# The moving operands of an fp32r product chain, placed 32 bytes further on in SBUF

### What is the reference?

```python
def mab(q, kv):
    s = scale * (q @ kv.T);  s = s - s.max(-1)
    a = exp(s);  a /= a.sum(-1) + 1e-09
    return a @ kv
y = mab(x, mab(inducing, x))                    # 12480 x 128
h = y @ w_in                                    # 12480 x 2048
y = (maximum(h, 0) + alpha * minimum(h, 0)) @ w_out
h = y @ w_in2
out = (h * cos(h)) @ w_out2                     # 12480 x 128
```

### What was edited?

The padding tile ahead of the moving operands grows from 16 to 24 fp32 values in each partition. All tiles allocated after it begin 32 bytes further on: the moving operands of TensorE lie at 32 modulo 256, and so do the other tiles there, which only ScalarE, VectorE, GpSimd and DMAs touch (`turns`, `angle`, `gate`, `a_split`, `a_val`, `a_halves`, `a_turned`, `out_stage`). The weights, which are allocated before it, stay on multiples of 256. No instruction is added, taken away or moved.

```diff
--- before.py
+++ after.py
@@ -117,7 +117,7 @@
             wi2 = sb("wi2", [128, F], F32, early)
             wo2 = sb("wo2", [128, FB, C], F32, early)
             wo1_prod = sb("wo1_prod", [128, QB, C], F32, early)
-        lines_between = sb("lines_between", [128, 16])
+        lines_between = sb("lines_between", [128, 24])
         relu_hi = sb("relu_hi", [128, 2, 2, TILE], F32R)
         relu_lo = sb("relu_lo", [128, 2, 2, TILE], F32R)
         a_t = sb("a_t", [128, 2, TILE], F32R)
```

### What does the profiler show before the change?

How to read it: one execution, slowest core, us unless ns; L and a number is a source line. 1 busy time by engine, 2 the same in 40 slices (tenths; PEclk the granted TensorE clock), 3 DMA queues, 4 the chain that set the end, 5 groups by cost and what they waited for, 6 DMA issues and landing times.

```text
span 961.7 us, 14111 instructions
## 1 busy us (share of the span) xinstructions
PE 943.5 (98%) x4524; PEld 772.2 (80%) x4524; DVE 783.0 (81%) x784; ACT 792.4 (82%) x884; POOL 522.2 (54%) x276
## 2 busy tenths in 40 slices
PE   7999999999999999999999999999999999999996
PEld 5667888888888888888888888888888888888885
DVE  5787888888888788888888788888788888888775
ACT  4368888888888888888888888888888888888885
POOL 0546565555555555555555555555555555555564
PEclk9999999999999999999999999999999999999999
DMA  9300001001001001001001001001001001000000
GB/s 336 109 0 12 12 13 23 12 12 22 11 11 22 12 11 22 11 11 22 11 11 22 11 11 22 10 12 22 10 12 22 8 14 22 8 15 16 1 12 16
DMA packets 73835, 23.24 MB, mean 24 GB/s; under 512 B 58048, under 2 KB 69456, under 8 KB 73552
## 3 DMA queue, kind: packets, MB, share of 16 engines
q1 hardware_dynamic: 73728, 22.87, 9.4%
q10 hardware_dynamic: 80, 0.02, 0.0%
HBM read 10.61 MB, written 6.39 MB: 18 GB/s over the span
## 4 chain that ended last, share of the span: by engine, by line
PE 93%; DVE 3%; ACT 2%; issue 1%; POOL 1%; DMA 1%; SPq 0%; DVEq 0%; ACTq 0%
PE y_ps L409 18%; PE y_ps L404 18%; PE y_ps L405 18%; PE u_ps L404 9%; PE u_ps L409 9%; PE u_ps L405 9%; PE t_ps L579 9%; DVE relu_lo L924 1%; PE u_ps L434 1%; PE u_ps L422 1%; PE y_ps L480 1%; DMA x_nat<-in_x 1%; PE y_ps L599 1%; PE t_ps L422 0%; ACT angle L704 0%
## 5 line engine op out<-in xcount | busy, mean ns | idle before, releaser
L1062 POOL TENSOR_TENSOR gate_lo<-gate,gate_hi 128x1024 fp32r<-128x1024 f32 (+1 forms) x199 | 468.3, 2353 | 386.6 <-ACT gate_hi L730 386.6
L949 DVE SCALAR_TENSOR_TENSOR gate<-u_ps,angle 128x1024 f32<-128x1024 f32 (+1 forms) x197 | 237.9, 1208 | 84.5 <-ACT angle L704 84.4
L710 ACT ACTIVATE turns<-u_ps 128x1024 int32<-128x1024 f32 (+1 forms) x198 | 200.4, 1012 | 123.6 <-PE u_ps L409 122.3
L907 DVE SCALAR_TENSOR_TENSOR angle<-turns,u_ps 128x1024 f32<-128x1024 int32 (+1 forms) x198 | 236.9, 1196 | 62.5 <-ACT turns L710 60.5
L924 DVE SCALAR_TENSOR_TENSOR relu_lo<-t_ps,relu_hi 128x1024 fp32r<-128x1024 f32 (+1 forms) x195 | 231.8, 1189 | 1.8 <-ACT relu_hi L716 1.7
L704 ACT ACTIVATE angle<-angle 128x1024 f32<-128x1024 f32 (+1 forms) x200 | 207.4, 1037 | 1.0 <-DVE angle L907 0.8
L730 ACT ACTIVATE gate_hi<-gate 128x1024 fp32r<-128x1024 f32 (+1 forms) x199 | 207.0, 1040 | 1.2 <-DVE gate L949 1.1
L716 ACT ACTIVATE relu_hi<-t_ps 128x1024 fp32r<-128x1024 f32 (+1 forms) x195 | 194.6, 998 | 2.6 <-PE t_ps L579 2.5
L404 PE MATMUL y_ps<-relu_hi,wo_hi 128*128 128x512 f32 (+1 forms) x402 | 154.4, 385 | 0.0
L404 PE MATMUL y_ps<-gate_hi,wo_hi 128*128 128x512 f32 (+1 forms) x398 | 153.3, 386 | 0.9 <-DVE out_stage L897 0.9
L405 PE MATMUL y_ps<-relu_hi,wo_lo 128*128 128x512 f32 (+1 forms) x402 | 154.0, 384 | 0.0
(11 more groups left out here) (146 smaller groups left out, 762.4 us busy)
## 6 DMA issues: line engine op xcount, KB each, us to landing
out<-out_stage SPq DMA_DIRECT2D x96, 64.0 KB, 2.2
x_nat<-in_x SPq DMA_DIRECT2D x11, 512.0 KB, 8.7
a_t<-a_turned SPq DMA_DIRECT2D x352, 16.0 KB, 1.8
wi<-in_moe_w_in SPq DMA_DIRECT2D x2, 1024.0 KB, 14.7
x_nat<-in_x SPq DMA_DIRECT2D x2, 256.0 KB, 2.8
a_t<-a_turned SPq DMA_DIRECT2D x12, 8.0 KB, 1.8
x_nat<-in_x SPq DMA_DIRECT2D x1, 96.0 KB, 10.8
out<-out_stage SPq DMA_DIRECT2D x4, 24.0 KB, 1.9
```

The source lines that it names most:

```text
L710: act.activation(turns[:, c.ring, :, 0:c.width()], u_banks(c), ACT.Identity, bias=0.25).then_inc(turns_set, 1)
L907: dve.scalar_tensor_tensor(out=angle[:, c.ring, :, 0:wide], in0=turns[:, c.ring, :, 0:wide], scalar=0.25, in1=u_banks(c), op0=ALU.subtract ...
L949: dve.scalar_tensor_tensor(out=gate_of(e), in0=u_banks(e), scalar=TWO_PI, in1=angle[:, e.ring, :, 0:e.width()], op0=ALU.mult, op1=ALU.mult ...
L1062: pool.tensor_tensor(lo[:, 0:n], gate_of(g)[:, 0:n], hi[:, 0:n], ALU.subtract).then_inc(gate_lo_set, 1)
```

### What were the times without the change?

| | |
|---|---|
| Time, median of 3 runs | 963.91 us (963.62 to 964.06) |
| Profiled execution, its own time | 963.45 us |
| Its span | 961.7 us |
| Mean granted TensorE clock | 0.999 |
| PE busy | 943.5 us, 98% (4,524 matmuls) |
| PEld (weight loads, overlapping PE) | 772.2 us, 80% |
| ACT busy | 792.4 us, 82% |
| DVE busy | 783.0 us, 81% |
| POOL busy | 522.2 us, 54% |
| Chain that ended last | PE 93%, DVE 3%, ACT 2% |

### Faster or slower?

The edit cost 2.5% of the run time.

| | before | after |
|---|---|---|
| Time, median of 5 runs | 964.06 us (963.62 to 964.55) | 988.88 us (987.49 to 989.44) |
| Span of the profiled execution | 961.7 us | 987.7 us |
| Mean granted TensorE clock | 0.999 | 0.999 |

The ratio is 1.0251, 95% interval 1.024 to 1.0262: the change makes the kernel 24.8 us slower.

A forecast was written before the change was run, and what follows sets the result against it. TensorE's product spacing was taken as the bound: 3,864 full products times 13.2 ns is 51 us, ending at 913 us if all returned; a quarter, 13 us, gave 951 us, range 912 to 972.

The forecast's parts named there:

- TensorE's stream sets the end: Whole span but first and last slice: TensorE busy nine tenths or more, steady chain products alone, 226.5 ns each.
- the other engines have slack: Steady step of 20 products: ACT's four instructions take about 4.09 us of 4.53; ACT, DVE and POOL have slack.
- The step that failed: Each full product: parting moving operand and weights returns up to 13.2 ns, 51 us in all; likeliest a quarter, 13 us.
- The other side: Each product: streams don't meet now, the shift makes them meet; 8 cycles (3.3 ns) more, 977 us; slower had chance 0.26.
- The third reading: Moving row: one lost cycle per 64 bytes; one more line costs 0.4 ns a product, 1.6 us; within 0.2%, chance 0.32.

### Why was the prediction wrong?

**The main cause.** In the steady part TensorE starts one product after another without waiting for any other engine, and the distance of two starts hangs on where the moving operand (the 512 columns that are streamed) lies in SBUF relative to the weights that are loaded for the next product meanwhile. With both at the same place modulo 256 bytes a product takes 226.5 ns; with the moving operand 32 bytes further on it takes 233.2 ns, 6.7 ns more. There are 3,864 full products: the stretch from the first to the last grew by 24.5 us, and the time by 24.8 us. It is shown from both sides: with the weights moved by the same 32 bytes the kernel took 964.3 us, as before the change, and with the weights moved alone and the moving operands left in place it took 988.1 us, as after it. All weights moved together in both. That the load beside the product is the one that counts is therefore an argument from the timeline, where a load starts with the product before its own, and not shown by itself.

**What held.** The prediction said that TensorE's stream sets the end, that no instruction changes, that the other engines have slack, and that everything turns on the nanoseconds of a product over its columns. All of it stands. ScalarE's instructions did not lengthen (1011 ns against 1012); it only waited 25 us longer for TensorE. With only the tiles shifted that TensorE does not read in these products, the time stayed at 964.4 us.

**The step that failed.** The prediction forecast 951 us, 912 to 972. It counted 32 cycles (13.2 ns) a product over the 512 columns, and took them for the price of two streams, moving operand and weights, that meet because they begin at the same place modulo 256; parting them was to give back a quarter of these cycles, 13 us. The count was right, its reading was not supported by any row: a remainder of the division says that something costs 13.2 ns, and not that the present placement is the cause of it. The runs showed the opposite sign. Of the placements tried, equal places are the cheapest, at zero or at 32 modulo 256 alike; a distance of 32 bytes either way costs 6.7 ns a product, and one of 64 bytes about 2.3 ns (the kernel took 973.2 us, 9.0 us more over the same 3,864 products).

**The other side.** The prediction did name the way it would be slower: the shift makes streams meet that had not met. It priced that at 8 cycles a product, 977 us, with no row behind the 8; the traces give 16 cycles, and the kernel took 989 us. Its range ended at 972 us and so left out even its own price of 977, though slower had a chance of 0.26. With 3,864 products each single cycle was worth 3,864 / 2.4 GHz = 1.6 us, so a price that no row gave needed a wide margin.

**The third reading** was that a moving row that starts off a multiple of 64 bytes spans one 64-byte line more, which costs 1.6 us and so next to nothing. It gives no 24.8 us. Nor does any other price of the moving operand's own start: moving the weights along could then not have brought back 964 us, and a shift by 64 bytes would have cost nothing, where it costs 9 us.

**What stays open.** That the two streams get in each other's way when SBUF is read is the likely mechanism, and only argued. With the weight loads of 12 of 20 products cut to half their columns, and the rows that these products write along with them, the kernel before became slower (974.9 us) and the changed one faster (982.3 us); so the cost is not simply one of the amount that is read, but the two cuts were not made apart. How the 32 cycles of the kernel before come about is not known. Other distances than 0, 32, 64 and 32 bytes the other way were not tried, so whether one brings the mean of a product below 226.5 ns is open. With 64 bytes some single products did lie 225 ns apart, among others at 232.

### What carries over to other kernels?

Where TensorE streams products back to back and each brings new weights, the distance of two products' starts, taken over a whole step of the chain of waits, is the number to watch: a few nanoseconds there, times thousands of products, are per cents of the run, while instruction counts, other engines and the clock look the same. A tile that grows by a few bytes can shift all tiles after it, so a change that should be harmless may carry such a loss; keep the distance of the moving operands from the weights modulo 256 fixed (0 was the best of those tried here), and time more than one distance. And a remainder that the model of a product does not explain is no gain to be forecast until a run has shown what it consists of, and it deserves a range with two sides.

### What did the hardware show that was not expected?

- The relative placement of two SBUF operands costs TensorE time, and not monotonically: 0, 32 and 64 bytes modulo 256 gave 226.5, 233.2 and 229 ns a product, and 32 bytes the other way 233.2 ns. The Trainium skill, page "SBUF — State Buffer", section "Who interferes with whom", gives TensorE independent read ports for moving operand and weight load, and says that it never waits on anyone. By that rule the placement would cost nothing; the traces disagree, by 6.7 ns a product, though no run here shows where the two reads meet.
- Shorter weight loads did not simply make the stream faster: with the loads of 12 of 20 products at 135 instead of 188 ns, and half the rows written by these products, a step of 20 products grew from 4.53 to 4.585 us in the layout before and fell from 4.665 to 4.635 us in the changed one.
